# The repeated period of a fused attention and MLP kernel in another order

## The diff under test

The list PERIOD is replaced by another order of the same words. No word is added or taken away, and the functions behind the words stay as they are. START and LAST keep their order (START's lines are only broken at other places, which the diff here leaves out). Every engine gets the order that the new list has for its own words.

```diff
@@ -323,14 +323,14 @@
         TREE = ("gates", "even", "odd", "self", "baseK", "baseQ", "pT", "pK", "pQ", "score", "mask", "copy")
 
         PERIOD = steps("""
-            hlo0 near0 up0 gates0 up1 sscale0 hhi0 xacc0 nsum0 hlo1 st0 hlo2 baseK0 ktr0 baseQ0 pT0 xadd0
-            pQ0 y0 sscale1 xacc1 norm0 xacc2 hlo3 kv0 hhi1 hlo4 up2 mask0 nsum1 mask1 ktok0 gates1 down0
-            hlo5 st1 pK1 neary0 up3 down1 pT1 xn0 hlo6 pQ1 up4 down2 ktr1 hhi2 score0 hhi3 xadd1 norm1 xl0
-            hlo7 pK2 up5 mask2 near1 pT2 up6 hhi4 ktok1 hhi5 pow0 mask3 down3 kv1 y1 pQ2 nsum2 down4 up7
-            xnt0 mask4 score1 up8 hhi6 down5 hhi7 up9 neary1 xh0 score2 near2 hhi8 hhi9 mask5 down6 down7
-            ktr2 hlo8 ktok2 hlo9 pow1 sscale2 pK3 xadd2 y2 copy3 kv2 pT3 pQ3 up10 st2 score3 down8 hhi10 xn1
-            pK4 up11 hhi11 pT4 xnt1 score4 xh1 norm2 pQ4 hlo10 xn2 down9 pK5 copy4 xh2 pT5 hlo11 xl1 pQ5 xl2
-            down10 copy5 xnt2 pK6 xout0 xout1 score5 pT6 xout2 neary2 pQ6 pow2 down11
+            hlo0 up0 up1 xacc0 nsum0 xacc1 xacc2 ktr0 near0 sscale0 y0 hhi0 kv0 hlo1 hlo2 st0 baseK0 ktok0 up2
+            baseQ0 down0 up3 down1 hlo3 up4 down2 hhi1 pT0 pQ0 xadd0 norm0 hlo4 hlo5 up5 xn0 up6 nsum1 mask0 mask1
+            score0 gates0 hhi2 neary0 gates1 hhi3 hlo6 pK1 pT1 pQ1 near1 xadd1 down3 down4 sscale1 ktr1 pow0 hhi4
+            st1 norm1 pK2 pT2 pQ2 xl0 hlo7 hhi5 hhi6 neary1 mask2 y1 pow1 kv1 up7 ktok1 xh0 mask3 score1 hhi7 near2
+            xnt0 up8 neary2 nsum2 down5 up9 mask4 mask5 sscale2 pow2 hlo8 pK3 hhi8 ktr2 score2 hhi9 hlo9 down6
+            down7 y2 pT3 kv2 pQ3 ktok2 up10 xadd2 st2 xn1 norm2 hhi10 copy3 xh1 score3 hhi11 xnt1 xh2 down8 pK4
+            up11 pT4 score4 copy4 copy5 xout0 xout1 xout2 pQ4 hlo10 xn2 xnt2 down9 xl1 xl2 down10 hlo11 down11 pK5
+            pT5 pQ5 pK6 pT6 score5 pQ6
             """)
```

More of the change, by code:

```diff
@@ L360, in phase_a @@
         START = placed("""
[L361 to L389, removed]
+            even0.a gates1.a baseK0.a baseQ0.a self0.a odd0.a warm0.0 diag0.0 even0.0 pT0.a gates1.0 pQ0.a baseK0.0
+            pK1.a score0.a odd0.0 wsub0.0 mask0.a baseQ0.0 whi0.0 whi1.0 pT0.0 warm1.0 wlo0.0 pQ0.0 warm2.0 near0.1
@@ new lines, in phase_a @@
+            self0.0 whi2.0 wsub1.0 mask1.a pT1.a pQ1.a score0.0 wlo1.0 wsub2.0 score1.a pK1.0 wsub3.0 mask0.0
+            gates0.1 score1.0 pT1.0 wsub4.0 mask1.0 pQ1.0 mask2.a warm3.0 pK2.a warm4.0 gates1.1 mask3.a pT2.a
+            score2.a wlo2.0 score2.0 wsub5.0 pK2.0 warm5.0 mask2.0 pT2.0 pQ2.a pQ2.0 score3.a warm6.0 wsub6.0
+            mask3.0 mask4.a pK3.a mask5.a pT3.a pK3.0 score3.0 wlo3.0 pQ3.a pT3.0 wlo4.0 mask4.0 pQ3.0 pK4.a
+            mask5.0 neary0.1 score4.a warm7.0 whi3.0 pT4.a wlo5.0 pQ4.a wsub7.0 score4.0 copy3.a baseK0.1 warm8.0
@@ new lines, in phase_a @@
+            warm9.0 wsub8.0 whi4.0 score5.a pK4.0 copy3.0 copy4.a score5.0 pT4.0 pK5.a warm10.0 pQ4.0 wlo6.0
+            copy4.0 pow0.0 warm11.0 y0.0 copy5.a ktr0.0 wsub9.0 baseQ0.1 kv0.0 pK5.0 pT5.a pT5.0 score0.1 warm12.0
+            warm13.0 wlo7.0 ktr1.0 pQ5.a pQ5.0 pK6.a wsub10.0 copy5.0 ktr2.0 pT6.a kv1.0 y1.0 xadd0.0 pQ6.a pK6.0
+            pow1.0 warm14.0 pT6.0 pow2.0 ktok0.0 wsub11.0 wsub12.0 pT0.1 pQ6.0 pQ0.1 score1.1 y2.0 nsum0.1 norm0.0
+            xnt0.0 kv2.0 wsub13.0 wsub14.0 mask0.1 whi5.0 st0.0 mask1.1 wlo8.0 azero0.2 pK1.1 ktok1.0 xn0.0 pT1.1
@@ new lines, in phase_a @@
+            xnt1.0 wsub15.0 score2.1 xacc0.0 sscale1.0 wlo9.0 pQ1.1 xnt2.0 whi6.0 xacc1.0 st1.0 norm1.0 wlo10.0
+            sscale2.0 up0.0 mask2.1 pK2.1 mask3.1 xl0.0 up1.0 pT2.1 xadd1.0 azero1.2 xacc2.0 xn1.0 score3.1 wlo11.0
+            near1.1 pQ2.1 gates0.2 norm2.0 down0.0 up2.0 xl1.0 score4.1 st2.0 xn2.0 pK3.1 xl2.0 down1.0 wlo12.0
+            whi7.0 mask4.1 pT3.1 up3.0 score5.1 ktok2.0 xh0.0 mask5.1 gates1.2 pQ3.1 xadd2.0 hlo0.0 baseK0.2 pK4.1
+            wlo13.0 wlo14.0 pT4.1 pow0.1 pQ4.1 hlo1.0 xh1.0 baseQ0.2 pK5.1 wlo15.0 azero2.2 xh2.0 hhi0.0 pT5.1
@@ new lines, in phase_a @@
+            hhi1.0 pQ5.1 hlo2.0 wlv8.0 hlo3.0 down2.0 up4.0 whi8.0 pK6.1 copy3.1 whi9.0 hhi2.0 copy4.1 down3.0
+            up5.0 wlv9.0 ktr0.1 y0.1 up6.0 pT6.1 hhi3.0 wlv10.0 pQ6.1 pT0.2 kv0.1 copy5.1 whi10.0 wlv11.0 hlo4.0
+            pQ0.2 sscale0.1 hhi4.0 score0.2 xadd0.1 down4.0 norm0.1 up7.0 nsum1.1 neary1.1 hlo5.0 down5.0 ktr1.1
+            whi11.0 ktok0.1 hhi5.0 mask0.2 st0.1 y1.1 hhi6.0 mask1.2 sscale1.1 kv1.1 pK1.2 hlo6.0 xn0.1 hhi7.0
+            pT1.2 hlo7.0 up8.0 xnt0.1 pQ1.2 xadd1.1 ktok1.1 st1.1 score1.2 norm1.1 hlo8.0 mask2.2 pK2.2 xl0.1 pT2.2
@@ new lines, in phase_a @@
+            pQ2.2 near2.1 xh0.1 down6.0 up9.0 mask3.2 down7.0 ktr2.1 pow1.1 score2.2 nsum2.1 sscale2.1 hhi8.0
+            mask4.2 pK3.2 kv2.1 up10.0 ktok2.1 mask5.2 xn1.1 pT3.2 hhi9.0 neary2.1 down8.0 hlo9.0 y2.1 st2.1
+            hhi10.0 hhi11.0 up11.0 xnt1.1 xh1.1 pQ3.2 score3.2 xadd2.1 copy3.2 copy4.2 xout0.0 hlo10.0 down9.0
+            norm2.1 hlo11.0 down10.0 pK4.2 xn2.1 pT4.2 pQ4.2 xout1.0 xl1.1 pK5.2 pT5.2 xh2.1 score4.2 down11.0
+            pQ5.2 pow2.1 xl2.1 pK6.2 xnt2.1 score5.2 pT6.2 xout2.0 pQ6.2 copy5.2
```

## What the kernel has to compute

```python
# attention, B=4, H=8, S=768, D=48
f = 1.0 / (1.0 + np.exp(-f_logit))
for t in range(S):
    state = f[:, :, t, :, None] * state + np.einsum('bhd,bhe->bhde', k[:, :, t], v[:, :, t])
    y[:, :, t] = np.einsum('bhd,bhde->bhe', q[:, :, t], state)
# MLP, d_model=384, hidden 1536
xn = (x - mu) / np.sqrt(var + 1e-06) * g_ln
x = x + np.maximum(xn @ w_ch1, 0.0) @ w_ch2
# second MLP, hidden 1024; conv_out: 3 taps over the tokens of h
h = np.maximum(x @ w_in, 0.0)
out = h * sigmoid(conv_out) @ w_out
```

## The kernel as it stood

| what | value |
|---|---|
| time, median of 3 runs | 711.55 us (710.49 to 715.48) |
| profiled execution, own time | 713.59 us |
| its span | 711.8 us |
| TensorE (PE) busy | 690.0 us, 97% |
| VectorE (DVE) busy | 529.7 us, 74% |
| ScalarE (ACT) busy | 316.0 us, 44% |
| GpSimd (POOL) busy | 155.7 us, 22% |
| DMA moved | 67.67 MB, mean 95 GB/s |

### Its profile

How to read it: one execution, slowest core, us unless ns; L and a number is a source line. 1 busy time by engine, 2 the same in 40 slices (tenths; PEclk the granted TensorE clock), 3 DMA queues, 4 the chain that set the end, 5 groups by cost and what they waited for, 6 DMA issues and landing times.

```text
span 711.8 us, 21089 instructions
## 1 busy us (share of the span) xinstructions
PE 690.0 (97%) x9230; PEld 644.4 (91%) x9230; DVE 529.7 (74%) x990; ACT 316.0 (44%) x607; POOL 155.7 (22%) x173
## 2 busy tenths in 40 slices
PE   5898999899999999999999999999999999999998
PEld 4676999799999999999999999999899999999997
DVE  5899899588788878868868864425387777777764
ACT  3366521521521431341251242234477676676764
POOL 4113023343244154234323333300000000000000
PEclk9799999999999999999999999999999999999999
DMA  8446121422522342342142112153202020220111
GB/s 334 145 138 214 54 101 42 142 91 101 180 91 102 117 152 102 102 169 102 58 170 99 60 35 73 40 187 102 72 1 78 0 77 20 58 77 1 38 39 38
DMA packets 23228, 67.67 MB, mean 95 GB/s; under 512 B 3808, under 2 KB 14816, under 8 KB 23136
## 3 DMA queue, kind: packets, MB, share of 16 engines
q1 hardware_dynamic: 23136, 66.32, 27.2%
HBM read 56.86 MB, written 9.45 MB: 93 GB/s over the span
## 4 chain that ended last, share of the span: by engine, by line
PE 85%; DVE 9%; issue 3%; DMA 1%; ACT 1%; SPq 0%; DVEq 0%; ACTq 0%
PE bank L1134 14%; PE bank L1136 13%; PE bank L1135 13%; PE bank L1329 9%; PE bank L1331 9%; PE bank L1330 9%; PE bank L1027 5%; PE bank L1073 3%; DVE Q L802 2%; PE bank L1067 2%; PE bank L1104 1%; PE bank L1128 1%; PE bank L1043 1%; DVE ST L886 1%; PE bank L1019 1%
## 5 line engine op out<-in xcount | busy, mean ns | idle before, releaser
L696 ACT ACTIVATE HHI<-bank 128x384 fp32r<-128x384 f32 x96 | 47.3, 492 | 200.7 <-PE bank L1136 200.5
L1306 DVE SCALAR_TENSOR_TENSOR TB<-HB,CW,TB 128x440 f32<-128x440 f32 x112 | 75.8, 677 | 50.2 <-ACT TB L1269 48.2
L1134 PE MATMUL bank<-XH,W1H 128*128 128x384 f32 x288 | 100.4, 348 | 3.2 <-DVE XL L924 2.1
L1134 PE MATMUL bank<-HHI,W2H 128*128 128x384 f32 x288 | 100.1, 347 | 0.0
L1136 PE MATMUL bank<-HHI,W2L 128*128 128x384 f32 x288 | 96.5, 335 | 1.8 <-issue 1.8
L1136 PE MATMUL bank<-XH,W1L 128*128 128x384 f32 x288 | 97.2, 337 | 0.0
L1135 PE MATMUL bank<-XL,W1H 128*128 128x384 f32 x288 | 96.9, 337 | 0.0
L1135 PE MATMUL bank<-HLO,W2H 128*128 128x384 f32 x288 | 96.4, 335 | 0.0
L928 DVE SCALAR_TENSOR_TENSOR HLO<-bank,HHI 128x384 fp32r<-128x384 f32 x96 | 52.4, 554 | 49.9 <-ACT HHI L696 49.2
L1027 PEld LDWEIGHTS bank<-Q,K 48*64 48x64 f32 (+4 forms) x3840 | 53.8, 128 | 15.4 <-issue 15.1
L1027 PE MATMUL bank<-Q,K 48*64 48x32 f32 (+4 forms) x3840 | 58.6, 214 | 4.5 <-DVE Q L802 3.5
(11 more groups left out here) (129 smaller groups left out, 1379.7 us busy)
## 6 DMA issues: line engine op xcount, KB each, us to landing
NEAR<-near SPq DMA_DIRECT2D x21, 960.0 KB, 4.7
K<-k SPq DMA_DIRECT2D x7, 768.0 KB, 4.6
F<-f SPq DMA_DIRECT2D x7, 768.0 KB, 6.2
Q<-q SPq DMA_DIRECT2D x7, 768.0 KB, 4.4
V<-v SPq DMA_DIRECT2D x8, 576.0 KB, 6.3
x2d<-X SPq DMA_DIRECT2D x8, 576.0 KB, 4.6
XB<-x2d SPq DMA_DIRECT2D x6, 663.0 KB, 6.0
out<-OB SPq DMA_DIRECT2D x6, 660.0 KB, 4.6
```

Source lines behind the costliest of these rows:

```text
L696: nc.scalar.activation(HHI[:, g % RA], ub[g % 2][:, 0:T], ACT.Relu).then_inc(hh_ready, 1)
L1134: mm(dst, ah, bh, start=start, stop=False, **kw)
L1306: nc.vector.scalar_tensor_tensor(out=TB[:, g % RB], in0=HB[:, g % RB, tap:tap + TB_], scalar=CW[:, g, tap:tap + 1], in1=TB[:, g % RB], op0 ...
```

## Expected

The prediction took TensorE to bound the five periods. From 711.6 us it added 2 to 5 us for new waits and took off 1 to 2 us for vanished ones; likeliest 712 us, range 708 to 719 us.

## Measured

Change in run time: -0.37%.

| | before | after |
|---|---|---|
| median of 22 runs each | 712.72 us (710.49 to 715.48) | 710.11 us (706.26 to 713.03) |
| ratio to before, 95% interval | 1 | 0.9963 (0.9948 to 0.9978) |
| span of the profiled execution | 711.8 us | 708.4 us |
| TensorE busy | 690.0 us | 689.2 us |
| VectorE busy | 529.7 us | 517.6 us |

A forecast was written before the change was run, and what follows sets the result against it.

The forecast's parts named there:

- TensorE bounds the stretch: Five periods, about 136 to 418 us: TensorE sets the time, idle at most 2.8 us in 120:160 and less later.
- The TensorE work stays, so the most that the change can give back is idle time: Five periods: queues are only permuted, so at most TensorE's idle time returns, under 4 us of 711.6, or 0.6%.
- the forecast's bound of 4 us: Five periods: the most the change can give back, TensorE's idle time inside them, under 4 us.
- 0.5 us lost a period at one or two places: TensorE in the five periods: half a microsecond of new waits at one or two places each, 2 to 5 us.
- the idle time of VectorE at the head of a period: Period's head: pK6 waits for score5 and hlo2 precedes st0, so VectorE idles longer than the earlier 2.4 and 1.6 us.
- The 2 to 5 us that the forecast added for waits: Five periods: time lost to new waits, from half a microsecond per period at one or two places.
- the 1 to 2 us that it took off for vanished waits: Five periods: time given back by old waits that vanish in the new order, 1 to 2 us.
- The margins are thin; hlo4 ends only some 0.7 us before up6 wants it: Each period: hlo4 ends some 0.7 us before up6, hlo7 some 0.6 us before up9; one slow Q multiply could eat one.
- Three or four failed margins a period make 724 us: Strongest slower case: thin margins fail every period, TensorE loses 2.5 us each time, 724 us; slower by over 1%: 0.17.

## Review

### Why the prediction was wrong: the same small matmuls got cheaper, and the margins held

**The outcome and its main cause.** The new order of the period made the kernel 0.37% faster (ratio 0.9963, 0.9948 to 0.9978; in a second comparison 0.9957, 0.994 to 0.9974), 2.6 to 2.9 us. The main cause is that TensorE spends 0.55 us a period less on the very same small matmuls (the transpositions and attention products between the matmuls of the MLP), 2.8 us over the five periods, because of the order in which they now stand. Half of it, 0.28 us, comes from one group, that of y0, in which TensorE now changes twice and not four times between full 128*128 weights and partial ones: its 61 matmuls took 3.22 us from start to start and now take 2.94 us, without idle time in either. Another 0.13 us comes from kv1 behind y1, and 0.14 us from three sets of transpositions that now stand behind products of the scores; there the number of changes between full and partial weights is the same before and after, and why the order matters is open.

Putting only the three xacc words together in the old list gave 711.03 us (0.9971, 0.9949 to 0.9993); taking them apart again in the new list gave 711.34 us (0.9981, 0.9963 to 0.9998), which by itself does not stand clear of the new list's own interval. The old list with that move and with kv1 behind y1, and VectorE's st1 moved to match, took 709.76 us (0.9963, 0.9949 to 0.9976), as much as the whole new list gives. Shorter waits were not needed: in a second pair of traces TensorE's named waits are 2.2 us before and 2.0 us after, and the new kernel was 2.9 us faster in that comparison.

**"TensorE bounds the stretch": right.** It was busy 55.1 to 56.7 of each period's 56 to 57 us before, and afterwards 55.1 us of the first and nearly all of the others.

**"The TensorE work stays, so the most that the change can give back is idle time": wrong, and this is the step that failed.** The busy share takes in what the order of the small matmuls costs, which the forecast put at nothing: 2.8 us came out of busy time. That the whole gain still lies under the forecast's bound of 4 us is luck, since the bound counted idle time alone. From an MLP matmul to a partial tile (kv, 128*48) the next start came after 0.27 us, to a full one (a transposition of K) after 0.17 us, the usual spacing. With kv0 to kv2 moved one step later, kv0 alone between MLP matmuls, the kernel took 715.91 us (1.0049, 1.0027 to 1.0072): the small groups cost 0.8 us a period more, and 2.2 us of new waits came in the pass behind the five periods. kv0 cost 0.70 us alone and 0.35 us in its group. With four words of full tiles moved apart the kernel took 710.95 us (0.9972, 0.9954 to 0.9989), and the groups cost only 0.20 to 0.28 us a period more. The Trainium skill has, in TensorEngine Tiling (Array Packing), Key Properties: "Changing tiling mode (not just tile) drains the TensorE". The rows are in line with it, with about 0.1 us at a change from full to partial. Whether the partial weights here run in another mode in that sense, and whether the price is a drain of the array and not something else that comes with the shape, no run here shows.

**"0.5 us lost a period at one or two places": did not happen.** The forecast took the idle time of VectorE at the head of a period for a danger. VectorE did idle there (2.3, 1.9 and 1.2 us in one period), but TensorE's named waits did not grow: from 4.5 us, of which 1.8 us was a single pause, to 1.5 us in one pair of traces, from 2.2 to 2.0 us in the other. The 2 to 5 us that the forecast added for waits were nothing, and the 1 to 2 us that it took off for vanished waits were 0.2 to 1.2 us beside the pause. With the terms set right, 2.8 us for the small matmuls and 0.2 to 1.2 us for the waits, the sum comes to some 708 us from the 711.55 us that stood there, and to some 709 us from the 712.72 us of all runs; 710.11 us was measured. The forecast's own terms made 711.5 to 715.5 us, and 712 us took the low end of that; the measured time lies in its range of 708 to 719 us, but the sign was wrong, since it added waits that never came and left out the gain in busy time.

**"The margins are thin; hlo4 ends only some 0.7 us before up6 wants it": right, and it shows what was at stake.** VectorE's sscale1 (two multiplications of ST) put back ahead of norm0 and hlo4 was enough for 717.03 us (1.0064, 1.0045 to 1.0083), with 6.4 us of waits for HLO in six places, and with 6.8 us at the lower clock level behind the longest of them (granted clock 0.51), worth up to 3.4 us by estimate. Part of the waits may come from a collision: in the trace before, VectorE's two ST multiplications of sscale1 ran from 262.69 us for 2.26 us in one period, while GpSimd multiplied the tile near:

```profile
262.69 2.26 DVE L886 TENSOR_TENSOR ST<-ST,CHUNK 48x192 f32<-48x192 f32 x2
```

```profile
261.83 1.81 POOL L586 TENSOR_TENSOR NEAR<-NEAR 128x384 f32<-128x384 f32 x1 [4.94 <-DMA NEAR<-near]
263.61 1.13 POOL L588 TENSOR_TENSOR NEAR<-NEAR 128x384 f32<-128x384 f32 x1
264.81 1.00 POOL L590 TENSOR_TENSOR NEAR<-NEAR 128x384 f32<-128x384 f32 x1
```

Where no such row of GpSimd overlaps it, one such multiplication takes 0.34 to 0.36 us. Over 192 to 418 us the twenty of them had a mean of 721 ns before, 431 ns after, and 621 ns with sscale1 put back. The Trainium skill's GPSIMD Engine Reference, in Specifications, has GpSimd share its SBUF interfaces with VectorE, in contention with VectorE instructions of two SBUF inputs, and these rows agree. So the new order has a lighter VectorE (517.6 us busy, not 529.7), but that this made the kernel faster is not shown: the old list with the two small moves on TensorE has 531.0 us on VectorE and took 709.76 us all the same. Nor were the collisions isolated: sscale1 at its old place also simply stands ahead of hlo4, by at least 0.7 us of its own work.

**"Three or four failed margins a period make 724 us": the right kind of danger, sized far too low for a list that does not match.** TensorE in the new order with the other engines in the old one took 761.3 us, the reverse 770.23 us. The merges put into TensorE's old list alone (xacc together, kv1 behind y1, xnt behind scores) took 726.38 us, with 7.3 us of waits for X and 7.6 us for Q, since VectorE had st1, which needs kv1, ahead of what score1 needs, and xl0 ahead of pK2. The whole new list does not pay these waits, because it moves VectorE's and ScalarE's words along.

**What stays open.** From the twelfth hhi of the opening to the end, two traces of the kernel before took 588.7 and 586.5 us, and two of the new one 582.6 and 583.6 us: 3 to 6 us apart, where the medians lie 2.6 to 2.9 us apart. The opening, the same in both, took 121.8 to 125.8 us in these four, which is more than the difference sought, so a single pair of traces cannot close the sum to 1 us. Nor is it settled why three waits of an up step for HLO (1.2 us together) went when only the xacc words moved, nor whether the new list with score0 ahead of up5 and up6, at 707.71 us (0.9937, 0.9918 to 0.9956) the best measured, is really better than the new one.

### What to carry to other kernels

When TensorE reads 97 to 100% busy, compare starts, not busy shares: the same matmuls in another order can take 9% less (3.22 against 2.94 us) without an idle moment in either. Keep matmuls of one tile shape together, but move the work of the other engines along with them; a merge worth 0.1 us on TensorE cost up to 1.5 us a period where VectorE's queue was left as it was. And test a reordering in every engine at once or in one small matched pair; halves of a matched order say nothing about the whole (761 and 770 us against 710 us). Read the waits to the end of the phase and not only in the repeated part: a move here cost 2.2 us of waits in the pass behind the repeated periods.

### What the runs showed of the hardware

- A change from full to partial tiles took about 0.1 us (0.27 against 0.17 us from start to start). kv0 alone between MLP matmuls cost 0.70 us, in a group of its own shape 0.35 us.
- Order matters a little within a group too: three transpositions of XN added 0.27 to 0.28 us behind a score, 0.32 to 0.34 us ahead of one and cost 0.33 us alone; four of K added 0.39 us behind score0, 0.43 us ahead of it and cost 0.44 to 0.46 us alone.
- VectorE's multiplication of 48x192 elements took 0.99 to 1.16 us in the trace before where GpSimd's multiplications on near overlapped most of it, and 0.34 to 0.36 us without. The overlap alone does not always stretch it: in another execution of the kernel before, one took 0.36 us with 0.34 us of it inside such a row.
- Where TensorE waited some 6 us a period, its granted clock fell in parts of the periods (0.85 over one stretch of 23 us); in the kernels before and after it was 1.00 in all of them. In the old list with three merges on TensorE alone, which waited some 3 us a period, it fell twice, for 3.4 us each. With waits of 6.4 us in all, in the new list with sscale1 put back, it fell once, to 0.51 for 6.9 us, behind a wait of 1.9 us.
